# Transposing queries and keys in two row tiles of 64 tokens instead of one of 128

## The edit

Each transpose of 128 tokens is split in two: tokens 0 to 63, on the upper 64 rows of the array, go to one bank for all eight heads, tokens 64 to 127, on the lower 64 rows, to the other. Before, one bank held heads 0 to 3 and the other heads 4 to 7, with all tokens. There is one signal behind the 16 transposes of a tensor instead of one per bank, and one wait ahead of them. ScalarE copies each bank with all eight heads into half the tokens of `qd` or `kd`, in runs of 64. The first keys' transpose waits for both copies of the queries, the first scores for both of the keys.

```diff
-    DA, DP = 32, 64
+    DA, DP, HT = 32, 64, P // 2
@@ load_hidden, and alike in turns
-                    sp.wait_ge(cols_made, 4 * M)
+                    sp.wait_ge(cols_made, 2 * M)
@@ channels_out
-                for half, bank in enumerate(halves(m)):
-                    act.wait_ge(cols_made, 4 * m + 2 * i + half + 1)
-                    if used(m) and half == 0:
-                        if i == 0:
-                            act.wait_ge(y_made, used(m))
-                        else:
-                            act.wait_ge(scores_made, 2 * used(m))
-                            if m > B:
-                                act.wait_ge(state_ready, sums_before(m) - B)
-                    sc.copy(dst[:, 4 * half:4 * half + 4].rearrange("d h t -> d (h t)"), bank[0:D2, :]).then_inc(done, 1)
+                act.wait_ge(cols_made, 2 * m + i + 1)
+                if used(m):
+                    if i == 0:
+                        act.wait_ge(y_made, used(m))
+                    else:
+                        act.wait_ge(scores_made, 2 * used(m))
+                        if m > B:
+                            act.wait_ge(state_ready, sums_before(m) - B)
+                for r, bank in enumerate(halves(m)):
+                    sc.copy(dst[:, :, r * HT:(r + 1) * HT], split(bank[0:D2, :], H)).then_inc(done, 1)
@@ columns
-                for half, bank in enumerate(halves(m)):
-                    if i == 0:
-                        pe.wait_ge(turned, m + 1)
-                        if used(m) and half == 0:
-                            pe.wait_ge(x_lo, used(m))
-                        if used(m) and half == 1:
-                            pe.wait_ge(masked, 2 * used(m))
-                            if m > 2:
-                                pe.wait_ge(sum_ready, sums_before(m))
-                    else:
-                        pe.wait_ge(q_out, 2 * m + half + 1)
-                    for h in range(4):
-                        ins = tr(bank[0:D2, h * P:(h + 1) * P],
-                                 rot[:, i, 4 * half + h].rearrange("p r d -> p (r d)"), ident[:])
-                    ins.then_inc(cols_made, 1)
+                banks = halves(m)
+                if i == 0:
+                    pe.wait_ge(turned, m + 1)
+                    if used(m):
+                        pe.wait_ge(x_lo, used(m))
+                        pe.wait_ge(masked, 2 * used(m))
+                        if m > 2:
+                            pe.wait_ge(sum_ready, sums_before(m))
+                else:
+                    pe.wait_ge(q_out, 2 * m + 2)
+                for h in range(H):
+                    cols = rot[:, i, h].rearrange("p r d -> p (r d)")
+                    for r, bank in enumerate(banks):
+                        rows = slice(r * HT, (r + 1) * HT)
+                        ins = tr(bank[0:D2, h * HT:(h + 1) * HT], cols[rows], ident[rows, rows])
+                ins.then_inc(cols_made, 1)
@@ scores
-                    pe.wait_ge(k_out, 2 * m + half + 1)
+                    pe.wait_ge(k_out, 2 * m + 2)
```

More of the change, by code:

```diff
@@ L701, in turns @@
                 if m:
-                    dve.wait_ge(cols_made, 4 * m)
+                    dve.wait_ge(cols_made, 2 * m)
                     dve.wait_ge(state_made, sums_before(m))
```

## The program it belongs to

```python
def _attn_ref(q, k, v, a_re, a_im):
    mag = np.sqrt(a_re * a_re + a_im * a_im)
    scale = np.minimum(mag, 0.999) / (mag + 1e-06)
    a_re_n, a_im_n = (a_re * scale, a_im * scale)
    for t in range(S):
        ar, ai = (a_re_n[:, :, t, :, None], a_im_n[:, :, t, :, None])
        new_re = ar * S_re - ai * S_im
        new_im = ar * S_im + ai * S_re
        kv = np.einsum('bhd,bhe->bhde', k[:, :, t], v[:, :, t])
        S_re, S_im = (new_re + kv, new_im)
        y[:, :, t] = np.einsum('bhd,bhde->bhe', q[:, :, t], S_re)

x = y.transpose(0, 2, 1, 3).reshape(B * S, H * D)      # 3072 x 384
h = x @ w_in;  x = np.maximum(0.01 * h, h) @ w_out
h = x @ w2_in; out = np.where(h > 0, h, np.exp(np.minimum(h, 0)) - 1) @ w2_out
```

## Baseline

| | |
|---|---|
| median of 3 runs | 1040.41 us |
| profiled execution | 1041.8 us, span 1040.1 us |
| TensorE matmuls busy | 999.0 us (96%) |
| TensorE weight loads busy | 896.6 us (86%) |
| VectorE busy | 674.2 us (65%) |
| ScalarE busy | 575.9 us (55%) |
| chain that ended last | PE 90%, DVE 7%, issue 1%, ACT 1% |
| feed-forward matmuls in that chain | line 867: 37%, line 887: 33% |
| transposes in that chain, line 949 | 2% on `even`, 2% on `odd` |

### One profiled run, no edit

How to read it: one execution, slowest core, us unless ns; L and a number is a source line. 1 busy time by engine, 2 the same in 40 slices (tenths; PEclk the granted TensorE clock), 3 DMA queues, 4 the chain that set the end, 5 groups by cost and what they waited for, 6 DMA issues and landing times.

```text
span 1040.1 us, 19276 instructions
## 1 busy us (share of the span) xinstructions
PE 999.0 (96%) x7566; PEld 896.6 (86%) x7566; DVE 674.2 (65%) x1361; ACT 575.9 (55%) x1089; POOL 3.5 (0%) x22
## 2 busy tenths in 40 slices
PE   1789999999999999999999999999999999999998
PEld 1678999988888888888888999999999999999997
DVE  7998988887778777777744476545444444444443
ACT  8987877777777777667652365333333233332322
POOL 1000000000000000000000000000000000000000
PEclk8899999999999999999999999999999999999999
DMA  7554332422222232223100244001010010010000
GB/s 151 103 125 103 70 55 46 79 39 39 62 39 40 39 70 41 45 40 84 39 1 1 91 129 138 1 1 62 1 61 1 1 61 1 23 39 1 31 1 34
DMA packets 163762, 51.65 MB, mean 50 GB/s; under 512 B 139217, under 2 KB 159825, under 8 KB 163665
## 3 DMA queue, kind: packets, MB, share of 16 engines
q1 hardware_dynamic: 163664, 50.35, 21.6%
HBM read 40.89 MB, written 9.44 MB: 48 GB/s over the span
## 4 chain that ended last, share of the span: by engine, by line
PE 90%; DVE 7%; issue 1%; ACT 1%; DMA 0%; SPq 0%; DVEq 0%; ACTq 0%
PE ph L867 37%; PE acc L887 33%; PE even L887 5%; PE even L949 2%; PE odd L949 2%; PE even L957 2%; PE odd L957 2%; PE even L979 1%; PE odd L1006 1%; PE chain L899 1%; PE even L988 1%; PE even L983 1%; PE even L992 1%; DVE qk L681 1%; PE chain L919 1%
## 5 line engine op out<-in xcount | busy, mean ns | idle before, releaser
L373 ACT CAST g_hi<-gf 128x512 fp32r<-128x512 f32 (+2 forms) x208 | 122.4, 588 | 217.1 <-PE even L887 128.9
L867 PE MATMUL ph<-x_hi,w_lo 128*128 128x512 f32 (+2 forms) x624 | 235.3, 377 | 0.0
L867 PE MATMUL ph<-x_lo,w_hi 128*128 128x512 f32 (+2 forms) x624 | 234.9, 376 | 0.0
L867 PE MATMUL ph<-x_hi,w_hi 128*128 128x512 f32 (+2 forms) x624 | 233.9, 375 | 0.0
L365 ACT ACTIVATE gx<-ph 128x512 f32<-128x512 f32 (+2 forms) x208 | 117.7, 566 | 158.2 <-PE ph L867 157.7
L570 DVE TENSOR_TENSOR g_lo<-gf,g_hi 128x512 fp32r<-128x512 f32 (+2 forms) x208 | 134.6, 647 | 106.6 <-ACT g_hi L373 106.1
L867 PEld LDWEIGHTS ph<-x_hi,w_lo 128*128 128x128 f32 x624 | 118.0, 189 | 19.0
L867 PEld LDWEIGHTS ph<-x_lo,w_hi 128*128 128x128 f32 x624 | 118.1, 189 | 16.7
L867 PEld LDWEIGHTS ph<-x_hi,w_hi 128*128 128x128 f32 x624 | 118.2, 189 | 16.2
L887 PE MATMUL acc<-g_hi,w_hi 128*128 128x512 f32 (+2 forms) x336 | 129.1, 384 | 0.4 <-DVE g_lo L570 0.2
L887 PE MATMUL acc<-g_hi,w_lo 128*128 128x512 f32 (+2 forms) x336 | 121.4, 361 | 0.0
(11 more groups left out here) (217 smaller groups left out, 1509.5 us busy)
## 6 DMA issues: line engine op xcount, KB each, us to landing
wraw<-in_moe_w_out SPq DMA_DIRECT2D x32, 192.0 KB
gate<-in_a_re SPq DMA_DIRECT2D x24, 192.0 KB, 4.1
gate<-in_a_im SPq DMA_DIRECT2D x24, 192.0 KB, 4.1
qk<-in_q SPq DMA_DIRECT2D x24, 192.0 KB, 3.1
qk<-in_k SPq DMA_DIRECT2D x24, 192.0 KB, 3.7
rot<-hidden SPq DMA_DIRECT2D x6, 768.0 KB, 5.9
out<-res SPq DMA_DIRECT2D x5, 768.0 KB, 4.3
wraw<-in_moe_w_in SPq DMA_DIRECT2D x48, 64.0 KB
```

Source lines behind the costliest of these rows:

```text
L373: sc.copy(gs[0][:, n % 2, 0:size], gf[:, n % 2, 0:size]).then_inc(g_hi, 1)
L867: ins = mm(ph[n % 2][:, 0:size], ws[hi][:, j, 0, kc * P:(kc + 1) * P], xs[lo][:, T % 2, kc, 0:size], start=i == 0, stop=i == KC * len(PART ...
```

## Measured

About level: a run takes 0.3% more time than it did.

The changed kernel takes 1044.44 us, the median of 6 runs (1043.92 to 1045.15), against 1040.9 us of the kernel before on the same chip (6 runs, 1039.01 to 1043.7). The ratio is 1.003, 95% interval 1.0015 to 1.0044: slower by 3 us, where 1027 us was forecast. In a second comparison, of 12 runs against 25, it took 1044.93 against 1041.91 us, ratio 1.0032 (1.0019 to 1.0044).

What follows compares the result with a forecast made beforehand. The prediction took TensorE to bound the kernel except in the first 45 us. At 0.55 to 0.6 us per call with everything, 48 x 0.3 = 14 us would be saved, likeliest 1027 us, range 1017 to 1044.

Steps and rivals of the forecast that it cites:

- TensorE bounds the kernel, so what it saves reaches the end: Where the change acts, TensorE is busy 96% of the span; savings reach the end nearly one for one.
- Two row tiles overlap, a pair at half of 110 ns: In the transposes, two neighbours on different rows and banks overlap; a call takes 0.44 us, 21 us less in all.
- 0.55 to 0.6 us per call with everything, 0.3 us saved, 14 us in all: Each tensor's transposes per chunk, with weight loads and shape changes counted: 48 x 0.3 = 14 us less, nearly all on the path.
- at most 0.09 us for each change of tile shape: Entering and leaving row tiles, two changes per call: 96 x 0.09 = 9 us, of which part is paid already.
- the 0.88 us taken for today's call: Eight full transposes and one matmul, 1.11 us, less the 0.23 us matmul pitch; 48 x 0.88 = 42 us.
- Little new waiting, since 5 us of matmuls lie between transposes and scores: Keys and scores wait for both copies; some 5 us of matmuls between them should leave little new waiting.
- set the first 45 us aside as paced by loads and VectorE: In the first 45 us loads and VectorE set the pace, so TensorE's savings or costs there were excepted.
- The strongest way to the other side: Row tiles do not overlap and switches drain the array: 96 switches add 9 us, 1050 us; slower by over 0.5% had 0.14.

Runs made afterwards that it cites:

- The late signal alone: The kernel before, but the copy of a tensor's first bank waits until both banks are transposed: 1043.86 us against 1041.63, ratio 1.0021.

## Afterwards

### Why the prediction was wrong

The change makes the kernel 3 us slower (1044.44 against 1040.9 us), and the main cause is the first 95 us: there the changed kernel falls 6.1 us behind in its profile, through its coarser waits (3.7 us with full transposes) and a lower clock of TensorE that comes with row tiles there, and the later chunks, where TensorE is the bound, win back 3.3 us. The prediction put the change at 1027 us, from a gain of 14 us and no loss. Point by point:

- **TensorE bounds the kernel, so what it saves reaches the end.** Right from some 95 us on: with the 64-row tiles and the coarser waits only from the fifth chunk on, the kernel took 1038.55 us against 1041.59 us, 3.0 us less (2.4 us in a first comparison), of the 3.6 us that its 40 calls gain by the rows.
- **Two row tiles overlap, a pair at half of 110 ns.** Right: pairs start together and follow each other every 55 ns. The prediction rested it on column tiles in another step of the kernel and misread them, though without harm: the 0.24 us that it gave to four of them are the time of eight, and a set of four follows a set of four every 0.11 us, as one full transpose does.
- **0.55 to 0.6 us per call with everything, 0.3 us saved, 14 us in all.** This is the step that failed first, by its size. It allowed at most 0.09 us for each change of tile shape, read from the entry into column tiles, and counted part of that as paid. One row-tiled pair put ahead of the full transposes 40 times cost 12.4 us, 0.31 us each, of which the pair itself is 0.055 us: in and out cost 0.26 us, where 0.11 to 0.16 us were left for it above the 0.44 us of the pairs. And the 0.88 us taken for today's call held 0.09 us of the first feed-forward matmul behind it, which the change cannot remove. Net a call saves 0.09 us (block 0.79 to 0.58, 0.09 more ahead, 0.03 more behind): by the prediction's way of counting it takes 0.88 - 0.09 = 0.79 us and not 0.55 to 0.6, and 48 calls save not 14 but 4 us.
- **Little new waiting, since 5 us of matmuls lie between transposes and scores.** This is the step that turned the sign. It holds in the steady part, where those matmuls exist. In the first chunks there are none yet: chunk 1's steps follow each other as soon as data allows. The coarser signal and waits with full transposes made the kernel 3.7 us slower (1045.06 against 1041.31 us). The late signal alone cost 2.2 us (1043.86 against 1041.63), the wait for both copies alone nothing (1041.7), both 3.7 us (1045.33 against 1041.59). In chunk 1 each alone delayed the scores by 0.5 us and both by 1.4 us, since one of the two overlaps between transposing and copying hides what the loss of the other exposes; for the whole kernel that the second adds to the first lies within the noise. The prediction set the first 45 us aside as paced by loads and VectorE; a longer chain of TensorE and ScalarE steps still delayed them.
- **What it had not at all: the granted clock.** Coarse waits everywhere and row tiles from the fifth chunk on took 1041.86 us; adding the row tiles of the first four chunks, which is the changed kernel, took 1044.93 us beside it. Those 3.1 us come with more time at half clock early: 0.70 granted between 43 and 60 us in the changed kernel's profile, 0.90 before. Of 32 runs with row tiles in the first four chunks 25 had a mean clock of 0.985 or less; of 100 runs of variants without them 2, and of 106 runs of the kernel before none. That the tiles bring the lower clock is shown by this; by what way they do is not. Nor is it shown that the clock makes the whole 3.1 us: one chunk's steps from the first transpose to the scores took 4.88 us at half clock and 3.62 us mostly at full, and runs of the kernel before with a low clock took 2.6 us more, but no run changed the clock alone.
- **The strongest way to the other side** named no overlap and 9 us of switches, 1050 us. The switches were there, and larger, 48 x 0.26 = 12.5 us; the overlap paid for them and 4 us more.

The sum as measured: 3.7 us for the waits, 3.1 us for the row tiles in the first four chunks, less some 3 us won later, makes 3.8 us; measured was 3.0 to 3.5 us. The middle term is the weak one. With full transposes in the later chunks, waits and tiles in the first four cost 4.2 us together (1045.52 against 1041.31), and with tiles in the first eight 5.5 us (1047.39 against 1041.91). So the early tiles cost 0.5 us by one comparison and 3.1 us by another, and why is open.

### What to carry to other kernels

Row tiles halve the time of a run of short transposes only if the run is long against the switch into and out of them: here 16 tiles save 0.35 us and the switch takes 0.26 us back. Merging signals and waits cost nothing here where other work filled the gap, and 3.7 us where the pipeline was filling, so price such a change in both places. A change can be applied where it wins alone: with row tiles only from the fifth chunk on the kernel is 0.25% faster than before (ratio 0.9975, 0.9963 to 0.9987), with them everywhere 0.3% slower.

### What the runs showed of the hardware

- A 64x64 row-tiled transpose alone costs as much as a pair: 55 ns. With the eight upper tiles issued ahead of the eight lower ones, the first lower tile's matmul started at 405.44 us and an upper one, issued before it, at 405.48 us: TensorE began a matmul ahead of an earlier one on other rows. The Trainium skill, TensorE: Matmul & The Clock Gate, The mechanism, says that matmuls are strict in their order of start and end, and that only weight loads are pulled ahead; here the measurement shows otherwise for starts.
- The granted clock of a profile can be too high early on, because the first stretch at half clock can be missing from it. One profile of the kernel before has 0.51 from 20 to 34 us; one of the kernel with the waits for two copies alone has 1.00 there, and yet its first transposes take just as long, 0.21 us each. The first two lines are of the kernel before, the other two of the one with these waits:

```profile
20.00:34.00 14.00, 5.73 (x28) 4.50 (x31) 12.57 (x30) 13.47 (x26) 0.00 (x0) 0.51 0.66 108
30.73 1.09 PE L949 MATMUL even<-ident,rot 128*96 128x128 f32 x4 [1.82 <-DVE rot L706]
20.00:34.00 14.00, 5.70 (x25) 4.44 (x28) 12.59 (x29) 13.46 (x25) 0.00 (x0) 1.00 0.67 109
30.76 1.09 PE L949 MATMUL even<-ident,rot 128*96 128x128 f32 x4 [1.83 <-DVE rot L706]
```

  In the mean over the span this makes 14 x 0.49 / 1040 = 0.007. So a low clock is read from how long instructions took, too.
- Extra matmuls in TensorE's gaps of the first 24 us (28 and 40 records) moved the low clock (0.66 granted from 10 to 20 us and from 30 to 40 us, 0.83 between) and did not remove it.
- The same changed kernel ran with the clock at half for the whole of 34 to 43 us in one profile (0.50) and mostly at full in another (0.88), and the time of its 18 runs spread from 1043.07 to 1047.87 us.
